# Values' second panel split in one piece ahead of chunk 1's gates, and chunk 0's last tanh behind them

**Trace summary.** One profiled execution on the slowest core, in us unless ns is written; L12 is line 12 of the kernel. 1 busy time (PEld: TensorE's weight loads), 2 busy tenths in 40 slices (PEclk: granted clock), 3 DMA queues, 4 the chain that ended last, 5 costly groups with the idle time before them and its releaser, 6 DMA issues.

```text
span 433.2 us, 10214 instructions
## 1 busy us (share of the span) xinstructions
PE 418.6 (97%) x3680; PEld 384.8 (89%) x3680; DVE 317.1 (73%) x1109; ACT 275.7 (64%) x885; POOL 86.6 (20%) x121
## 2 busy tenths in 40 slices
PE   7879999699999999999999999999999999999997
PEld 5557689698899989998889988998889999999997
DVE  5978969768966788288994788378894778457750
ACT  3867883957668754587767854487666954276132
POOL 2142659620002300050000500032000320023000
PEclk9999999979999999999999999999999999999999
DMA  8873220002112002300223002120211000000002
GB/s 296 313 264 92 73 76 2 0 2 73 42 53 75 2 6 72 127 2 2 76 64 101 2 3 74 58 71 2 75 50 67 2 2 2 28 29 2 0 17 94
DMA packets 24274, 25.84 MB, mean 60 GB/s; under 512 B 6048, under 2 KB 18336, under 8 KB 24224
## 3 DMA queue, kind: packets, MB, share of 16 engines
q1 hardware_dynamic: 23696, 24.93, 17.8%
q10 hardware_dynamic: 528, 0.26, 0.2%
HBM read 20.47 MB, written 4.72 MB: 58 GB/s over the span
## 4 chain that ended last, share of the span: by engine, by line
PE 78%; DVE 13%; ACT 5%; issue 2%; DMA 1%; DVEq 0%; ACTq 0%
PE bank L1019 20%; PE bank L1020 20%; PE bank L1021 20%; PE bank L993 6%; PE bank L946 5%; PE bank L962 5%; PE bank L1072 2%; DVE gate L864 2%; DVE conv L806 2%; ACT conv L593 1%; DVE wide_all L712 1%; DVE probs_all L712 1%; DVE wide_all L744 1%; ACT bank L584 1%; DMA k_all<-k_t 1%
## 5 line engine op out<-in xcount | busy, mean ns | idle before, releaser
L1019 PE MATMUL bank<-g_hi,w_hi 128*128 128x288 f32 x384 | 115.9, 302 | 0.0
L1020 PE MATMUL bank<-g_lo,w_hi 128*128 128x288 f32 x384 | 113.3, 295 | 0.0
L1021 PE MATMUL bank<-g_hi,w_lo 128*128 128x288 f32 x384 | 113.1, 295 | 0.0
L475 POOL TENSOR_TENSOR g_lo<-conv,g_hi 128x288 fp32r<-128x288 f32 x64 | 52.9, 828 | 287.6 <-ACT g_hi L606 287.5
L1019 PE MATMUL bank<-x_hi,w_hi 128*128 128x290 f32 (+1 forms) x352 | 105.2, 299 | 3.5 <-issue 3.5
L806 DVE SCALAR_TENSOR_TENSOR conv<-bank,taps,conv 128x288 f32<-128x288 f32 (+1 forms) x128 | 65.6, 514 | 55.7 <-ACT conv L593 55.4
L1020 PE MATMUL bank<-x_lo,w_hi 128*128 128x290 f32 (+1 forms) x352 | 105.2, 299 | 0.0
L1021 PE MATMUL bank<-x_hi,w_lo 128*128 128x290 f32 (+1 forms) x352 | 104.8, 298 | 0.0
L1019 PEld LDWEIGHTS bank<-g_hi,w_hi 128*128 128x128 f32 x384 | 72.2, 188 | 0.2 <-POOL g_lo L475 0.2
L1020 PEld LDWEIGHTS bank<-g_lo,w_hi 128*128 128x128 f32 x384 | 72.3, 188 | 0.0
L1021 PEld LDWEIGHTS bank<-g_hi,w_lo 128*128 128x128 f32 x384 | 72.2, 188 | 0.0
(11 more groups left out here) (63 smaller groups left out, 592.4 us busy)
## 6 DMA issues: line engine op xcount, KB each, us to landing
w_raw<-panels SPq DMA_DIRECT2D x12, 512.0 KB, 6.3
y_t<-y_sb SPq DMA_DIRECT2D x32, 144.0 KB, 1.7
q_tile<-q_t SPq DMA_DIRECT2D x16, 256.0 KB, 3.1
v_tile<-v_tiles SPq DMA_DIRECT2D x16, 256.0 KB, 2.8
k_all<-k_t SPq DMA_DIRECT2D x15, 256.0 KB, 3.8
q_tile<-q_t SPq DMA_DIRECT2D x4, 128.0 KB, 2.9
k_all<-k_t SPq DMA_DIRECT2D x4, 128.0 KB, 3.0
v_tile<-v_tiles SPq DMA_DIRECT2D x4, 128.0 KB, 2.6
```

What stands on the lines that cost most here:

```text
L475: pool.tensor_tensor(g1_lo[:, m, :], conv[n % DEPTH][:, :], g1_hi[:, m, :], ALU.subtract).then_inc(g1_lo_done, 1)
L1019: pe.matmul(out, w_hi[:, p, col:col + P], hi(k), start=start, stop=False)
L1020: pe.matmul(out, w_hi[:, p, col:col + P], lo(k), start=False, stop=False)
L1021: last = pe.matmul(out, w_lo[:, p, col:col + P], hi(k), start=False, stop=stop)
```

**Old kernel.**

- time, median of 3 runs: 433.66 us (433.41 to 434.07)
- profiled execution, its own time: 435.01 us
- its span: 433.2 us
- PE busy: 418.6 us (97%)
- DVE busy: 317.1 us (73%)
- ACT busy: 275.7 us (64%)
- POOL busy: 86.6 us (20%)
- chain that ended last: PE 78%, DVE 13%, ACT 5%, issue 2%
- mean granted TensorE clock: 0.992

**Computes.**

```python
mask = (rel >= 0) & (rel < 128)                       # 4 x 8 heads, 576 rows of 64
attn = softmax(where(mask, q @ k.T / 8 + slope * -abs(rel), -1e9))
x = (attn @ v).transpose(0, 2, 1, 3).reshape(4, 576, 512)

h = maximum(x @ w_in, 0)                              # 512 -> 1024, "up"
x = (h * sigmoid(conv3(h))) @ w_out                   # 1024 -> 512, "down"

gate = sigmoid(causal_conv5(x))
y = (gate * (x @ w_val)) @ w_out2                     # "val", then "out", both 512 -> 512
```

**Patch.** GpSimd's four subtractions for the low half of the values' second panel stood in beats 2 to 5 of chunk 1, one in each, behind that beat's `g1_low`. They now stand together in beat 1, ahead of the first `g1_low` of chunk 1. ScalarE's tanh over the fourth block of chunk 0's second gate stood at the end of beat 23 of chunk 0. It now stands in beat 8 of chunk 1, just ahead of the tanh of chunk 1's eighth block. `KM - 1` is 3, `BEATS - 1` is 23, `KW` is 8.

```diff
@@ GpSimd, beat
                 if c == 0 and j == DOWN0 + P_OUT:
                     for at in range(0, PANEL, PIECE):
                         val_low(P_VAL, at)
-                if c == 1 and 2 <= j < 2 + PANEL // PIECE:
-                    val_low(P_VAL + 1, PIECE * (j - 2))
+                if c == 1 and j == 1:
+
+                    for at in range(0, PANEL, PIECE):
+                        val_low(P_VAL + 1, at)
@@ ScalarE, beat
                 if c < CHUNKS and j < KW:
                     center_rows(c, j)
+                if c == 1 and j == KW:
+                    gate2_rows(0, KM - 1)
                 if c < CHUNKS and 1 <= j < KW + 1:
                     gate_rows(c, j - 1)
...
                 if c < CHUNKS and j >= OUT0 + 2:
                     gate2_rows(c, 2 * (j - OUT0) - KM)
-                    gate2_rows(c, 2 * (j - OUT0) - KM + 1)
+                    if c > 0 or j < BEATS - 1:
+
+                        gate2_rows(c, 2 * (j - OUT0) - KM + 1)
```

**Effect.** Change in run time: -0.72%.

| | before | after |
|---|---|---|
| time, median | 434.10 us (433.41 to 435.54) | 430.95 us (430.67 to 431.58) |
| ratio | | 0.9928, 95% interval 0.9911 to 0.9945 |
| span of the profiled execution | 433.2 us | 429.8 us |
| its own time | 435.01 us | 431.58 us |
| its mean granted TensorE clock | 0.992 | 1.000 |

The medians are those of six runs each. The change makes the kernel faster by 3.15 us (0.7%). A gain of 5.2 us was forecast, and a time of 428.5 us; the measured one lies above the forecast range of 427.6 to 430.3 us.

A forecast was written before the change was run, and what follows sets the result against it. TensorE was taken to set the end, with 78% of the span by the chain of waits. 2.7 us of earlier start plus 2.7 us of clock made 5.4 us, less 0.3 us, giving 428.5 us, range 427.6 to 430.3.

The forecast's parts named there:

- 2.7 + 2.7 - 0.3: Chunk 0's value projection: 2.7 us earlier start, 2.7 us from no clock fall, less 0.3 us at later attention slots.
- both halves were needed for the start: Chunk 0's value projection: panel pieces alone start it near 85.3; with the tanh moved too, about 83.9 instead of 86.6.
- The forecast start of 83.9: Start of chunk 0's value projection on TensorE, moved from 86.6 to about 83.9, 2.7 us earlier.
- the moved tanh costs nothing: ScalarE in chunk 1: the moved tanh falls into 0.7 us in which ScalarE waits anyway.
- the clock gives back 2.7 us: Two value blocks after the gap: 5.9 us at clock 0.50 become about 3.2 us, as shorter idleness brings no fall.
- TensorE's lead over VectorE costs 0.3 us: Attention slots after the value projection: TensorE gains more than VectorE and meets it sooner, so 0.3 us is taken off.
- the gain of 5.3 us in place of 5.4: Chunk 0's value projection: earlier start and kept clock together forecast at 5.4 us, before the 0.3 us taken off.

**Why the gain was 3.15 us and not 5.2 us.**

**The main cause of the gain.** The changed kernel is faster because TensorE idles 0.7 us in place of 3.45 us before the value product of chunk 0, and because the granted clock then stays at 1.00 through that product. With both halves the two value blocks behind the gap take 3.4 us; before they took 5.93 us in one execution and 4.88 us in another. The clock is a part of its own: the kernel before with 22 products in that gap whose results nobody reads, and nothing moved, took 3.36 us for the two blocks, and its median span fell from 432.2 to 430.75 us, though its measured time didn't fall clearly (ratio 0.9985, 0.9967 to 1.0002). Part of the gain is lost again: 1.1 us of waiting for ScalarE in a later attention slot. So 2.8 us of earlier start and 1.45 us of clock, less 1.1 us, give 3.15 us, where the prediction had 2.7 + 2.7 - 0.3 = 5.1 us (its 428.5 us are 5.2 below 433.66). The three measured terms come from different runs, traces for two of them and median spans for the clock, so that they fit to the hundredth is in part luck.

The traces say the same. In each, this is the time from the start of chunk 1's last up product to the start of down's first product, with the value product, two attention slots and any wait between them; one profile stands behind each row but the one for both:

| kernel | us |
|---|---|
| before, the profile that the prediction rested on (mean clock 0.992) | 15.8 |
| before, another profile (0.996) | 14.8 |
| before, with 22 extra products in the gap | 13.6 |
| panel alone | 13.1 |
| tanh alone | 11.9 |
| both, in each of two profiles | 11.7 |
| panel, and ScalarE's copy ahead | 12.0 |
| both, and ScalarE's copy ahead | 10.5 |

Against the profile at 0.996 the change is worth 3.1 us, which is what the times show; against the one at 0.992 it is worth 4.2 us.

**That both halves were needed for the start: right, but not for the time.** With the panel alone the idleness is 2.1 us, with the tanh alone 2.0 us, with both 0.7 us. The forecast start of 83.9 is 83.85 in the changed kernel's trace once the 0.83 us are taken off that this execution lost at its start, and 83.62 in a second trace. But the start that the panel adds to the tanh is nearly all spent waiting in the slot: 11.7 us in place of 11.9 in the table, and 430.76 against 431.28 us in time, with overlapping intervals. Once ScalarE's copy was moved too, the wait was gone.

**That the moved tanh costs nothing: right.** It runs in time that ScalarE spent waiting; 0.37 us of idleness are left behind it. Alone, with the panel left where it was, it took the kernel from 434.1 to 431.3 us; the panel alone only reached 432.5 us. The prediction gave them about equal weight and had not seen why the tanh is the better half: it lets VectorE run 1.4 us earlier along with TensorE. With the tanh alone TensorE comes to the first attention slot 4.0 us earlier, 2.6 us more than VectorE gains, and doesn't wait; with the panel alone it is 3.9 us and VectorE gains nothing, and it waits 1.1 us.

**That the clock gives back 2.7 us: the first step that failed.** I took the 5.9 us of two value blocks at half clock as what every execution pays, and subtracted the gain from the median of 433.66 us. The row was read correctly, but it came from an execution that took 435.01 us by itself. Over 49 executions of the kernel before, the mean clock is 0.995 or 0.996 in 26, with a mean span of 431.9 us, and 0.992 in 16, with 433.1 us; in five it is 1.000, which leaves no room for a fall of such a length. A second profile shows that the same 3.45 us of idleness then cost 4.88 us for these blocks. By the median span, filling the gap was worth 1.45 us, not 2.7. Taken from 435.01, the terms give the changed kernel well: 435.0 - 5.3 + 1.1 = 430.8 us, and the trace of the changed kernel that wasn't late at its start belongs to an execution of 430.60 us. Taken from 433.66 they count 1.35 us that this median doesn't hold. This is the larger part of the 2.45 us between 428.5 and 430.95 us. (The gain missed its forecast by only 2.05 us, since the kernel before had a median of 434.10 us in the six runs.)

The page TensorE: Matmul & The Clock Gate of the Trainium skill says, in its section What's actually happening, that the number of slow products at the start of one kernel varies from run to run. It speaks of the start; this case's traces show the like in the middle: 5.93 and 4.88 us for the same blocks behind the same 3.45 us.

**That TensorE's lead over VectorE costs 0.3 us: the second step that failed.** That TensorE would meet VectorE sooner was named, but the wait came from ScalarE, and the size was off: it costs 1.1 us. The term was a guess, not worked out from rows. TensorE gained 5.3 us up to the first attention slot and VectorE 1.4 us. The chain of waits of the changed kernel shows what TensorE then stands on at the slot ahead of down (start, us, what):

```profile
93.92 0.37 DVE gate L838
...
94.32 0.02 ACT g_hi L620
...
94.66 0.26 ACT probs_t L549
94.92 0.16 ACT probs_t L552
...
95.22 0.41 PE bank L968 x2
```

TensorE's second transposed step needs ScalarE's copy of the first. In ScalarE's order the copy stands behind the rounding of the second gate's fourth block, and that waits for VectorE's gating, which comes behind the softmax work of the slot before. The copy itself needed nothing of it. With the copy set ahead of those roundings the wait fell from 1.1 to 0 us and the kernel took 429.68 us (ratio 0.9895, 0.9873 to 0.9916), in place of 430.76 us. The same copy moved with the panel alone took that wait away too (12.0 us in place of 13.1 in the table). So the limit was ScalarE's order, not VectorE's pace.

The page PSUM — Partial Sum Buffer of the Trainium skill says, in its section Engine vs sequencer instructions, that ScalarE's queue is strictly first in, first out. The trace agrees: the copy starts only at 94.66, behind the rounding, with its transposed input ready since about 92.8. TensorE's row of that transposed step:

```profile
92.36 0.38 PE L968 MATMUL bank<-identity,probs_all 128*128 128x128 f32 x2
```

**What is left** of the miss is 2.45 - 1.35 - 0.8 = 0.3 us. Of it 0.1 us is the gain of 5.3 us in place of 5.4, and the rest is about the scatter of the changed kernel's medians (430.95 and 430.76 us in two sets of runs).

**What to carry to other kernels.**

A profile is one execution: set its own time beside the median before a term is taken from it, above all where the term is a fall of the clock, and subtract it from the time of that execution or not at all. When an engine is to arrive earlier at a meeting point, follow what it meets there for each partner: how much does that partner gain, and what stands ahead of the needed instruction in its order. An instruction that waits for another engine and stands in front of one that doesn't is worth swapping as soon as the bottleneck gets ahead; here one such swap was worth another 1.1 us.

**What the runs showed of the hardware that I had not expected.**

- The same idleness of 3.45 us was followed by a granted clock of 0.50 from about 85.5 to 92.4 in one execution and from about 87.3 to 90.8 in another. In the second the fall began 1.3 us after TensorE had taken up work again. Five of 49 executions of this kernel have a mean clock of 1.000 and so had neither.
- An idleness of 1.84 us was followed by such a fall too, 1.3 us after work had begun again; five of ten executions of that kernel had a mean clock of 0.996, the others 0.999 or 1.000. In the profiles with 2.0, 2.1 and 2.1 us of idleness (tanh alone, panel alone, panel and copy) there was none in this stretch. An idleness of 0.7 us was followed by none in the traces of three executions.
- A mean clock below 1 needn't come from this gap. In the profile of the kernel with the panel and the copy moved, 0.996 is a fall in the first stage, while the value product ran at 1.00 (stretch, length, busy PE, PEld, DVE, ACT, POOL, PEclk, DMA, GB/s):

```profile
10.00:12.00 2.00, 2.00 (x19) 1.30 (x20) 1.82 (x10) 1.34 (x7) 0.00 (x0) 0.50 1.05 367
```

- With 22 extra products the time beyond the span grew from 1.8 us to 2.1 us and, in seven of twelve executions, to 3.0 to 3.8 us. With 12 extra products it was 1.8 us. No view of the trace covers that time, and the cause stays open.
